# Attention operands laid out ahead of the launch: queries with zeros beside them, keys by feature, overlapping value rows with ones

**Profile.** One profiled execution on the slowest core, in us unless ns is written; L12 is line 12 of the kernel. 1 busy time (PEld: TensorE's weight loads), 2 busy tenths in 40 slices (PEclk: granted clock), 3 DMA queues, 4 the chain that ended last, 5 costly groups with the idle time before them and its releaser, 6 DMA issues.

```text
span 594.2 us, 10243 instructions
## 1 busy us (share of the span) xinstructions
PE 566.6 (95%) x3096; PEld 466.6 (79%) x3097; DVE 333.0 (56%) x931; ACT 241.8 (41%) x456; POOL 122.5 (21%) x135
## 2 busy tenths in 40 slices
PE   3799998999999999999999999999999999999997
PEld 2677977878878888888668888888888888888886
DVE  3878689668872684532677745554533434533333
ACT  3578766545322472321227333334333333332331
POOL 5666645303710001000100422004100000200000
PEclk9999999869999999999999999999999999999999
DMA  8979843893556553821125500000100000100001
GB/s 155 186 157 197 165 94 111 298 376 117 206 185 242 178 177 104 302 99 35 58 85 213 213 1 0 1 0 1 71 2 0 2 1 0 72 0 1 0 1 71
DMA packets 62103, 61.98 MB, mean 104 GB/s; under 512 B 45488, under 2 KB 45744, under 8 KB 61040
## 3 DMA queue, kind: packets, MB, share of 16 engines
q1 hardware_dynamic: 57328, 47.79, 28.7%
q0 software_dynamic: 3440, 11.32, 5.0%
q10 hardware_dynamic: 1296, 2.38, 1.3%
HBM read 48.58 MB, written 12.89 MB: 103 GB/s over the span
## 4 chain that ended last, share of the span: by engine, by line
PE 87%; DVE 6%; issue 2%; ACT 2%; DMA 2%; DVEq 0%; SPq 0%; ACTq 0%; POOL 0%; POOLq 0%
PE bank L2197 22%; PE bank L2184 22%; PE bank L1988 12%; PE bank L2015 11%; PE bank L1849 3%; PE bank L1822 2%; PE bank L1892 2%; PE bank L1874 2%; PE bank L1858 2%; PE bank L2000 1%; PE bank L1884 1%; PE bank L1976 1%; PE bank L2135 1%; DVE parts L1499 1%; PE bank L2091 1%
## 5 line engine op out<-in xcount | busy, mean ns | idle before, releaser
L2184 PE MATMUL bank<-parts 128*128 128x512 f32 x576 | 139.7, 392 | 0.4 <-DVE parts L1499 0.4
L2197 PE MATMUL bank<-parts 128*128 128x512 f32 x576 | 138.2, 389 | 0.0
L2197 PEld LDWEIGHTS bank<-parts 128*128 128x128 f32 x576 | 108.2, 188 | 22.4
L2184 PEld LDWEIGHTS bank<-parts 128*128 128x128 f32 x576 | 107.4, 188 | 22.7 <-issue 0.6
L1499 DVE TENSOR_TENSOR parts<-arena,parts 128x512 fp32r<-128x512 f32 (+1 forms) x108 | 78.2, 755 | 76.8 <-ACT parts L953 75.1
L1988 PE MATMUL bank<-parts 128*128 128x512 f32 x312 | 77.8, 406 | 1.1 <-DVE parts L1499 1.1
L2015 PE MATMUL bank<-parts 128*128 128x512 f32 x312 | 77.0, 398 | 0.8 <-DVE parts L1499 0.8
L1988 PEld LDWEIGHTS bank<-parts 128*128 128x128 f32 x312 | 59.6, 195 | 13.7 <-issue 1.6
L2015 PEld LDWEIGHTS bank<-parts 128*128 128x128 f32 x312 | 57.0, 188 | 12.3 <-DVE parts L1499 1.3
L953 ACT ACTIVATE parts<-arena 128x512 fp32r<-128x512 f32 x48 | 30.2, 630 | 82.9 <-PE bank L2197 82.9
L1792 DVE SCALAR_TENSOR_TENSOR parts<-bank,parts 128x512 fp32r<-128x512 f32 x48 | 33.2, 691 | 46.8 <-ACT parts L990 46.7
(11 more groups left out here) (247 smaller groups left out, 664.7 us busy)
## 6 DMA issues: line engine op xcount, KB each, us to landing
mid<-in_moe_w SPq DMA_DIRECT2D x16, 512.0 KB, 5.9
arena<-in_moe_w SPq DMA_DIRECT2D x16, 512.0 KB, 6.3
arena<-in_moe_w_ch SPq DMA_DIRECT2D x2, 2048.0 KB, 7.8
arena<-in_moe_w_ch SPq DMA_DIRECT2D x4, 1024.0 KB, 9.1
arena<-in_k SPq DMA_DIRECT2D x16, 192.0 KB, 3.3
arena<-in_q SPq DMA_DIRECT2D x16, 192.0 KB, 4.1
mid<-in_v SPq DMA_DIRECT2D x16, 192.0 KB
x_all<-folded_y SPq DMA_DIRECT2D x6, 512.0 KB, 6.4
```

The costliest lines, as they stand in the source:

```text
L2184: last = pe.matmul(bank[2 + f % 2][:, 0:GN], w[:, f % 2, r], x[:, par, c, :], start=(c == 0 and w is m1_hi and x is cT_hi), stop=(c == DC ...
L2197: last = pe.matmul(bank[4 + t][:, :], x[:, f % 2, r], w[:, f % 2, :], start=(f == 0 and x is g_hi and w is m2_hi), stop=(f == MC - 1 and w ...
```

**Timings so far.**

| | before |
|---|---|
| time, median of 3 | 595.13 us (592.87 to 597.75) |
| the profiled execution | 596.45 us, its span 594.2 us |
| TensorE busy | 566.6 us, 95% of the span |
| VectorE, ScalarE, GpSimd busy | 333.0, 241.8, 122.5 us |
| DMA | 62,103 packets, 45,488 of them under 512 B; 61.98 MB |
| mean granted TensorE clock | 0.989 |

**Computes.**

```python
k_sum = k.reshape(B, H, nb, block, D).max(axis=3)
v_sum = v.reshape(B, H, nb, block, D).mean(axis=3)
scores_l = scale * np.matmul(q, k.transpose(0, 1, 3, 2))
mask_l = np.abs(pos[:, None] - pos[None, :]) < window
scores_s = scale * np.einsum('bhsd,bhnd->bhsn', q, k_sum) + np.log(block)
scores_all = np.concatenate([np.where(mask_l, scores_l, -1e9), scores_s], axis=-1)
a = softmax(scores_all)           # with 1e-9 added to the sum
out = np.matmul(a, np.concatenate([v, v_sum], axis=2))
x = moe(out)                      # argmax routing, two layers per expert
y = mixing_and_network(x)         # FFT over both axes, layer norm, two layers
```

**Modification.** Queries, keys and values are given to the kernel in rearranged arrays. Keys come as (pair, 128 features, 768 tokens), queries as (pair, 128 features, unit, head, 64) with zeros in the half of the other head, values as (pair, 94 window rows, unit, head, 65) with the ones in the last column. Each is one transfer a pair, straight into `kT`, `qT` and the lower rows of `vW`; `kT` has two buffers. The layout transposes on TensorE and the copies out of PSUM on ScalarE are gone. The scale -1/8 moves into the mask instruction on VectorE, whose constants are divided by 1/8. Block rows of the values are still loaded from the unchanged array.

```diff
-    put("mask", -mask)
+    put("mask", mask / SCALE)
...
+        kT = a(2 * KTW).rearrange("p (b s) -> p b s", b=2)
...
-            def load_qk(i):
-                for raw, dram, signal in ((k_raw, k_dram, k_in), (q_raw, q_dram, q_in)):
-                    for hh in range(2):
-                        sp.dma_start(raw[:, :, hh, :], dram[bass.ds(2 * i + hh, 1)].rearrange("a p t d -> p (a t) d")).then_inc(signal, 16)
+            def load_k(i, par):
+                sp.dma_start(kT[:, par, PRE:PRE + S], k[i]).then_inc(k_in[par], 16)
+
+            def load_q(i, par):
+                sp.dma_start(qT[:, par].rearrange("p u h q -> p (u h q)"), q[i]).then_inc(q_in[par], 16)
...
-                for hh in range(2):
-                    vh = v_dram[bass.ds(2 * i + hh, 1)].rearrange("a s d -> (a s) d")
...
+                sp.dma_start(vW[NB:KW, par].rearrange("p u h e -> p (u h e)"), v_win[i]).then_inc(v_in[par], 16)
...
-            load_qk(0)
+            load_k(0, 0)
+            load_q(0, 0)
...
             load_blocks(0, 0)
             load_v(0, 0)
+            load_k(1, 1)
             load_blocks(1, 1)
+            load_q(1, 1)
             def next_pair(i, par, more=True, constants=False):
-                sp.wait_ge(qk_ps, 3 * (i + 1))
-                load_qk(i + 1)
+                sp.wait_ge(av_ps, ST * i + SIX)
+                load_v(i + 1, 1 - par)
                 if more:
                     sp.wait_ge(vsum_ok, i + 1)
                     load_blocks(i + 2, par)
+                    sp.wait_ge(kwin_ok, i + 1)
+                    sp.wait_ge(kmax_ok, i + 1)
+                    load_k(i + 2, par)
...
-                sp.wait_ge(av_ps, ST * i + SIX)
-                load_v(i + 1, 1 - par)
+                if more:
+                    sp.wait_ge(s_ps, ST * (i + 1))
+                    load_q(i + 2, par)
...
             def windows(i, par, first=False):
-                pool.wait_ge(qk_sb, 3 * i + 1)
+                pool.wait_ge(k_in[par], 16 * ((i + 2) // 2))
+                if not first:
+                    pool.wait_ge(masked_ok, ST * (i - 1) + THREE)
...
-                    if 1 <= t < 4 and not last_pair:
-                        stage(i + 1, 1 - par, t - 1)
...
-                                                    scale=1.0, scalar=3.0e38, op0=ALU.add, op1=ALU.min, accum_out=neg_max[:, slot + a:slot + a + 1])
+                                                    scale=-SCALE, scalar=3.0e38, op0=ALU.add, op1=ALU.min, accum_out=neg_max[:, slot + a:slot + a + 1])
...
-                    if t < 3 and not last_pair:
-                        stage(i + 1, 1 - par, t)
```

More of the change, by code:

```diff
@@ L168, in with_gates, with build @@
     return np.ascontiguousarray(np.concatenate([consts[:, :lo], gates, consts[:, hi:]], 1))
-def build(nc, q, k, v, w1, w2, ch1, ch2, consts, four, out):
+def build(nc, q, k, v, w1, w2, ch1, ch2, v_win, consts, four, out):
     cols = shape_constants()[0]
@@ L216, in build @@
         a = Cut(arena)
-        q_raw, k_raw = (a(ST * P).rearrange("p (t h d) -> p t h d", t=ST, h=2) for _ in range(2))
         qT = a(4 * S).rearrange("p (b u h q) -> p b u h q", b=2, u=UNITS, h=2)
-        kT = a(KTW)
         k_win = a(2 * UNITS * KW).rearrange("p (b u n) -> p b u n", b=2, u=UNITS)
@@ L346, in pair_of @@
             return [sem(f"{name}{i}") for i in range(n)]
-        ident_in, consts_in, tables_in, cleared, v_cleared, k_in, q_in = sems("ident_in consts_in tables_in cleared v_cleared k_in q_in")
-        v_in = pair_of("v_in")
-        qk_ps, qk_sb, kmax_ok, ksum_ok, kwin_ok, halved, vsum_ok, vmean_ok = sems("qk_ps qk_sb kmax_ok ksum_ok kwin_ok halved vsum_ok vmean_ok")
+        ident_in, consts_in, tables_in, cleared, v_cleared = sems("ident_in consts_in tables_in cleared v_cleared")
+        k_in, q_in, v_in = pair_of("k_in"), pair_of("q_in"), pair_of("v_in")
+        kmax_ok, ksum_ok, kwin_ok, halved, vsum_ok, vmean_ok = sems("kmax_ok ksum_ok kwin_ok halved vsum_ok vmean_ok")
         blocks_set, = sems("blocks_set")
@@ L423, in build @@
         block = ctx.enter_context(nc.Block())
-        q_dram = q.rearrange("b h (t p) d -> (b h) p t d", p=P)
-        k_dram = k.rearrange("b h (t p) d -> (b h) p t d", p=P)
         v_dram = v.rearrange("b h s d -> (b h) s d")
@@ L523, in _ @@
                     load_w1(e, 2 + n, w1_first[2 + n])
-            sp.wait_ge(qk_ps, 3 * PAIRS)
             sp.wait_ge(s_ps, ST * PAIRS)
@@ L581, in _, with windows @@
             pool.memset(zero_row, 0.0).then_inc(v_cleared, 1)
-            def windows(i, par):
+            def windows(i, par, first=False):
                 half = UNITS // 2
-                early = kT[:, 0:S].rearrange("p (u n) -> p u n", u=UNITS)
-                late = kT[:, HQ:].rearrange("p (u n) -> p u n", u=UNITS)[:, :, 0:WK - HQ]
-                pool.wait_ge(qk_sb, 3 * i + 1)
+                early = kT[:, par, 0:S].rearrange("p (u n) -> p u n", u=UNITS)
+                late = kT[:, par, HQ:].rearrange("p (u n) -> p u n", u=UNITS)[:, :, 0:WK - HQ]
+                pool.wait_ge(k_in[par], 16 * ((i + 2) // 2))
+                if not first:
+                    pool.wait_ge(masked_ok, ST * (i - 1) + THREE)
                 pool.sem_inc(waited, 1)
                 pool.tensor_copy(k_win[:, par, 0:half, NB:NB + HQ], early[:, 0:half])
-                pool.wait_ge(qk_sb, 3 * i + 2)
-                pool.sem_inc(waited, 1)
                 pool.tensor_copy(k_win[:, par, half:UNITS, NB:NB + HQ], early[:, half:UNITS])
@@ L616, in block_sums, with keys @@
                 pool.tensor_tensor(block_sum[:, par], blocks[:, par, 0:n], blocks[:, par, n:2 * n], ALU.add).then_inc(vsum_ok, 1)
-            def keys(i, par):
-                windows(i, par)
+            def keys(i, par, first=False):
+                windows(i, par, first)
                 block_max_columns(i, par)
             pool.sem_inc(ksum_ok, 1)
-            keys(0, 0)
+            pool.wait_ge(cleared, 1)
+            keys(0, 0, True)
             block_sums(1, 1, True)
@@ L728, in _ @@
             act.wait_ge(cleared, 1)
[L730 to L745, removed]
+            act.activation(neg_max[:, 0:1], kT[:, 0, 0:1], ACT.Exp).then_inc(warm, 1)
             def block_mean_rows(i, par, hh):
@@ L797, in gate_rows @@
                 act.activation(xT_gate[:, n % 2, :], gate_bank(n)[:, :], ACT.Copy).then_inc(xg_sb, 1)
-            for piece in range(3):
-                stage(0, 0, piece)
             with act.Fori(0, HP // 2) as step:
@@ L1023, in _ @@
             dve.memset(probs[:, :, :, KW:KG], GUARD)
-            for tile in (qT, xa[:, :, DM + 2:XW], kT[:, 0:PRE], oh, capped[:, 0:1]):
+            for tile in (xa[:, :, DM + 2:XW], kT[:, :, 0:PRE], oh, capped[:, 0:1]):
                 dve.memset(tile, 0.0)
             dve.memset(table_i[:, :], 0)
-            link(dve.memset(kT[:, PRE + S:KTW], 0.0))
+            link(dve.memset(kT[:, :, PRE + S:KTW], 0.0))
             dve.sem_inc(cleared, 1)
@@ L1033, in block_max @@
             def block_max(i, par):
-                dve.wait_ge(qk_sb, 3 * i + 2)
+                dve.wait_ge(k_in[par], 16 * ((i + 2) // 2))
                 dve.wait_ge(ksum_ok, i + 1)
-                dve.tensor_reduce(k_max, kT[:, PRE:PRE + S].rearrange("p (n j) -> p n j", j=BLOCK), axis=AX.X, op=ALU.max).then_inc(kmax_ok, 1)
+                dve.tensor_reduce(k_max, kT[:, par, PRE:PRE + S].rearrange("p (n j) -> p n j", j=BLOCK), axis=AX.X, op=ALU.max).then_inc(kmax_ok, 1)
             def mask_scores(i, par, t):
@@ L1817, in _ @@
             pe.wait_ge(ident_in, 16)
[L1820 to L1838, removed]
             def scores(i, par, t):
                 if t == 0:
-                    pe.wait_ge(qk_sb, 3 * i + 3)
+                    pe.wait_ge(q_in[par], 16 * ((i + 2) // 2))
                     pe.wait_ge(kwin_ok, i + 1)
@@ L1866, in values @@
                 if t == 0:
-                    pe.wait_ge(v_in[par], 128 * ((i + 2) // 2))
+                    pe.wait_ge(v_in[par], 16 * ((i + 2) // 2))
                     pe.wait_ge(vmean_ok, i + 1)
@@ L1957, in attend @@
                 values(i, par, ST - 1)
-            for piece in range(3):
-                stage(0, 0, piece)
+            pe.wait_ge(cleared, 1)
             scores(0, 0, 0)
@@ L2237 @@
     arrays = {f"in_{n}": np.ascontiguousarray(inputs[n]) for n in names}
+    arrays["in_k"] = np.ascontiguousarray(arrays["in_k"].reshape(PAIRS, 2, S, D).transpose(0, 1, 3, 2)).reshape(PAIRS, 2 * D, S)
+    queries = np.zeros((PAIRS, 2, D, UNITS, 2, HQ), np.float32)
+    for hh in range(2):
+        queries[:, hh, :, :, hh] = arrays["in_q"].reshape(PAIRS, 2, UNITS, HQ, D)[:, hh].transpose(0, 3, 1, 2)
+    arrays["in_q"] = queries.reshape(PAIRS, P, UNITS * 2 * HQ)
+    values = np.zeros((PAIRS, 2, PRE + S + HQ, DV), np.float32)
+    values[..., D] = 1.0
+    values[:, :, PRE:PRE + S, 0:D] = arrays["in_v"].reshape(PAIRS, 2, S, D)
+    rows = HQ * np.arange(UNITS)[None, :] + np.arange(WK)[:, None]
```

(1 more changed line is left out.)

**Forecast.** The prediction took TensorE, with VectorE close behind, to bound the attention stage. Gains of 6 (four plain pairs), 1.5 (first routing pair), 1 (last two before the routing table) and 2 (start) gave 585 us, range 578 to 591.

**Effect.** Change in run time: +9.1%.

| | before | after |
|---|---|---|
| time, median of 4 | 596.01 us (592.87 to 597.75) | 650.4 us (644.99 to 653.86) |
| ratio, 95% interval | | 1.0906 (1.0867 to 1.0945) |
| the profiled execution, its span | 596.45, 594.2 us | 644.99, 643.0 us |
| DMA packets under 512 B | 45,488 | 2,256 |
| bytes over the span | 61.98 MB | 65.29 MB |

A forecast was written before the change was run, and what follows sets the result against it.

The forecast's parts named there:

- The step that failed: Attention loads: bytes grow by zeros and ones, but fewer, longer rows replace 256-byte pieces, so no new DMA wait.
- The slower side that was named: Attention loads: DMA time follows bytes, four pairs each some 2.3 us longer, 604 us; slower by over 1% had chance 0.04.
- TensorE's 12 us of transposes and ScalarE's copies: Attention loop, seven pairs: some 12 us of transposes leave TensorE, about 3 us a pair of PSUM copies leave ScalarE.
- The start: Before the first scores: they wait for GpSimd instead of transposes, at about 10 us instead of 11.97, a gain of 2.
- The gain of about 10 us: Whole kernel: attention pairs and start together save about 10 us, giving 585 us; experts and last network unchanged.
- a pair at 8.5 us instead of 10: Attention pair: about 10 us falls to 8.5, with TensorE at some 7.7 and VectorE at some 8.1.

**Why the prediction was wrong.**

- **Main cause.** The kernel became slower, 596.01 to 650.4 us, because the value windows have 94 rows. One load of 94 rows ran with only about two packets in progress (0.238 us each) and took 12 to 15 us, longer than a whole pair of heads had taken (10 us). Of what stood behind it in the queue a part waited for its end, and a load has landed only with its last part: 8 of a pair's 48 block rows came late. GpSimd waited 77.7 us for them, and its key copies, which come after the block sums, held TensorE 42.6 us, 9.4 of them ahead of the first scores (all such waits before came to 1.7 us). With 95 rows (four to five packets in progress) the kernel took 623.79 us, with 96 rows 597.04. The 94-row load alone, put into the kernel before, took 643.18 us in one run.
- **The step that failed** was "become a few long rows instead of 256-byte pieces, so I expect no new DMA wait". It judged a transfer by bytes and length of row. Bytes rose only from 61.98 to 65.29 MB, and short packets fell from 45,488 to 2,256, as foreseen. What was missed is over how many engines a row count is dealt out. The Trainium skill's page "DMA: Bandwidth & Descriptors", section "Why a DMA increments its semaphore by 16 and not by 1", gives the rule of the largest divisor up to 16: two engines for 94 rows, five for 95, sixteen for 96. The packets in progress agree: on average at most 2.0 with 94, 4.0 to 4.9 with 95, up to 13 with 96.
- **The slower side that was named**, DMA time growing with the bytes to 604 us, was the wrong mechanism too. The DMA engines were less busy after (0.37 of them at 50 to 64 us, 1.11 before), because for much of the time that a value load ran only about two of sixteen worked.
- **TensorE's 12 us of transposes and ScalarE's copies** did leave: TensorE has 96 matmuls fewer, and ScalarE's busy time fell from 241.8 to 220.5 us.
- **The start** was right: the first scores came at 9.37 us, against about 10 expected and 11.97 before.
- **The gain of about 10 us** would not have come even with a good row count: 597.04 us with 96 rows is no change (0.9938 to 1.001), and with the old value loads and the rest of the change it was 597.16. The prediction put a pair at 8.5 us instead of 10, from TensorE's and VectorE's busy time, and left out GpSimd's serial work: five block sums and four key copies, 7.9 us from block rows to the next scores, plus waits for block rows and block maxima. Pairs 1 to 3 stayed 11 us apart, and the 2.6 us won at the start were lost by the fourth pair. With four of the block sums left out, the 96-row kernel reached its last pair 7.3 us sooner and ended 6.5 us ahead of the kernel before with the same sums left out; that one gained nothing in the attention. So GpSimd's block sums held back some 6.5 us of the expected 10. They cost the kernel before nothing, though, where GpSimd never waited for block rows: with 96 rows those of the fourth pair were asked for at 30.72 us and not at 26.97, behind the value load, and GpSimd began their sums at 39.77 us and not at 37.64, after a wait of 3.07. Whether asking for them sooner brings the gain back was not tried.
- **The clock** added to the loss as a consequence. Once TensorE sat idle for several microseconds a pair, its granted clock averaged 0.58 to 0.74 in the stretches from 36 to 128 us, so it was at the lower of its two levels (1.2 of 2.4 GHz) for much of them; before, it had been 1.00 from 24 to 112 us, and with 96 rows it was 0.93 to 1.00 from 36 to 96 us. Score steps beside the routing matmuls came 4.5 us apart after (105.36, 109.83, 114.29) and 2.8 before (65.67, 68.53, 71.31). How much of the 54 us this makes was not isolated. With 96 rows a group of four score matmuls still took 1.05 us at 28.19 us, where the kernel before had come down to 0.60 us at 23.48, so a part of the gain that did not come may lie there.

**What to carry to other kernels.**

Before making many transfers one, look at the row count of its outer dimension: 94 rows ran two packets at a time, 95 about five and 96 up to thirteen, and two rows of padding were worth 53 us here. A low DMA share with a flat, low rate while a load is awaited is the sign of it. And when work leaves the busiest engine, add up the serial chain of the engine that feeds it before booking the gain.

**What the runs showed of the hardware.**

- A transfer with two packets in progress held back a part of each later load of its queue, and the rest went past: 112 of a query load's 128 packets, 40 of a pair's 48 block rows. With 95 value rows 28 of the 48 went past. The 8 and the 20 that waited are two and five twelfths of 48, as if the block rows were dealt out over twelve engines and two or five of these were taken. What waited for such a load waited for the late part alone.
- One issue of two block-row loads lasted 6.55 us beside a 94-row load, where such a pair took 0.74 us at the start, and none of its packets began before it was over (the first at 22.43 us). What held it was not tried.

```profile
6.97 0.74 SPq L442 DMA_DIRECT2D mid<-in_v  x2
...
15.67 6.55 SPq L442 DMA_DIRECT2D mid<-in_v  x2
```

- With about five packets in progress a load of 95 rows took 5.0 to 8.6 us, not the 4.8 that 19 packets of 0.25 us would give.
